# Router logits of token blocks 0 and 1 computed on VectorE instead of TensorE

### Which function is being tuned?

```python
x = attention(q, k, v, lam)                      # (1536, 512)
h = x @ w_in                                     # 512 -> 2048
x = np.maximum(0.01 * h, h) @ w_out              # 2048 -> 512
logits = x @ w_gate + modality_bias[modality_id] # 512 -> 8
e_idx = np.argmax(logits, axis=1)
gate_w = softmax(logits)[arange(N), e_idx]
for e in range(8):
    mask = e_idx == e
    out[mask] = gate_w[mask, None] * (np.maximum(x[mask] @ w1[e], 0) @ w2[e])
```

### Which lines change?

The gate weights are loaded at the start, transposed on TensorE (4 transposes), copied by ScalarE and written to DRAM. Once attention is over they are read back to all 128 partitions as `wg_b` (8 x 512 float32 each, 2 MB in all). In blocks 1 and 2, VectorE makes the logits of the block before with one multiply-and-accumulate over 128 x 512 for each tile and expert: 4 tiles x 8 experts = 32 for a block, four in each of slices 0 to 7, two of these between the leaky ReLU and the low part of the same slice. TensorE's transposes and logits of blocks 0 and 1 are gone, and so are VectorE's copies to `x2T`. `route` moves from slice 3 to slice 8, `ranks` from behind slice 2 to behind slice 8, the scatter of slots four slices later. `x2_sb` has four slots for blocks 0 and 1. The last block's logits stay on TensorE.

```diff
@@ SyncE
             load_qk(1, 1)
+            sp.dma_start(wg[:], w_gate.rearrange("(c p) e -> p c e", p=P)).then_inc(s_wg, 16)
             sp.wait_ge(s_pow, 1)
             sp.dma_start(pow_d, pw[:]).then_inc(s_pow_d, 16)
...
             sp.wait_ge(s_xl, CHUNKS + 2)
+            sp.wait_ge(s_wgd, 16)
+            sp.dma_start(wg_b[:].rearrange("p e d -> p (e d)"), bass.AP(tensor=wgt_d.tensor, offset=0, ap=[[0, P], [1, E * DM]])
+                         ).then_inc(s_wgb, 16)
@@ GpSimd
-                for lo, hi in ((1, FC1 // 4), (FC1 // 4, FC1 // 2 - tail)):
+                for lo, hi in ((1, 6), (6, FC1 // 2 - tail)):
...
                     if lo == 1:
                         scatter_slots(t - 1)
@@ ScalarE
+            act.wait_ge(s_wgt, 1)
+            nc.scalar.activation(wgT[:], bank(7)[0:E, :], ACT.Copy).then_inc(s_wgc, 1)
+            act.wait_ge(s_wgc, 1)
+            act.dma_start(wgt_d, wgT[:]).then_inc(s_wgd, 16)
             for n in range(LEAD - 1):
                 attn(n, out_bank(n))
...
                     n = TPB * t + i
-                    if n >= X2R:
-                        act.wait_ge(s_x2t, n - X2R + 1)
-                        act.wait_ge(s_x2st[n % X2R], 16 * (n // X2R))
+                    old = [m for m in range(n) if x2_at(m) == x2_at(n)]
+                    if old:
+                        act.wait_ge(s_x2st[x2_at(n)], 16 * x2_count(old[-1]))
+                        if old[-1] < BY_DVE:
+                            act.wait_ge(s_vlg, E * (old[-1] + 1))
...
@@ VectorE
-            def leaky(n, r):
+            def leaky(n, r, between=None):
                 dve.wait_ge(s_hc, n + 1)
                 nc.vector.scalar_tensor_tensor(out=act_f[:, r, :], in0=bank(HID + r), scalar=0.01,
                                                in1=act_f[:, r, :], op0=ALU.mult, op1=ALU.max).then_inc(s_g, 1)
+                if between is not None:
+                    vector_logits(*between)
                 dve.wait_ge(s_gh, n + 1)
...
+            def vector_logits(n, e):
+
+                dve.wait_ge(s_x2, n + 1)
+                dve.wait_ge(s_wgb, 16)
+                for k in range(e, e + 2):
+                    if n > 0 or k > 0:
+                        dve.wait_ge(s_vlg, E * n + k)
+                    nc.vector.scalar_tensor_tensor(out=junk[:], in0=x2_sb[:, x2_at(n), :], scalar=1.0, in1=wg_b[:, k, :],
+                                                   op0=ALU.mult, op1=ALU.mult, accum_out=lg[:, n % TPB, k:k + 1]).then_inc(s_vlg, 1)
...
-                    for i in range(3):
-                        turned(t - 1, i)
-                        leaky(n0 + i, i % 2)
-                    turned(t - 1, 3)
-                    route(t - 1)
-                    gates(t - 1)
-                    leaky(n0 + 3, 1)
-                    slots(t - 1)
...
+                for i in range(FC2):
+                    n = TPB * (t - 1) + i // 2
+                    e = i % 2 * 4
+                    leaky(n0 + i, i % 2, between=(n, e))
+                    vector_logits(n, e + 2)
+                for i in range(FC2, FC1):
...
+                    leaky(n0 + i, i % 2)
+                    if i == FC2:
+                        route(t - 1)
+                    if i == FC2 + 2:
+                        gates(t - 1)
+                        slots(t - 1)
...
@@ TensorE
                 if n == 0:
+                    pe.wait_ge(s_wg, 16)
+                    for c in range(DC):
+                        mm = nc.tensor.transpose(bank(7)[0:E, c * P:(c + 1) * P], wg[:, c, :], ident[:])
+                    mm.then_inc(s_wgt, 1)
+                    pe.wait_ge(s_wgc, 1)
                     warm(WARM[1])
...
-                if t > 0:
-                    turn(t - 1, 0)
-                    layer1(n0 + 1, 1, t)
-                    logits(t - 1, 0)
-                    turn(t - 1, 1)
-                    pe.wait_ge(s_x2, TPB * t)
-                    layer2(n0, 0, first=True)
-                    logits(t - 1, 1)
-                    turn(t - 1, 2)
-                    layer1(n0 + 2, 0, t)
-                    logits(t - 1, 2)
-                    turn(t - 1, 3)
-                    layer2(n0 + 1, 1)
-                    logits(t - 1, 3)
-                    layer1(n0 + 3, 1, t)
-                    layer2(n0 + 2, 0)
-                    ranks(t - 1)
+                layer1(n0 + 1, 1, t)
+                pe.wait_ge(s_x2, TPB * t)
+                layer2(n0, 0, first=True)
...
+                with pe.Fori(1, 5) as j:
+                    pair(j)
+                ranks(t - 1)
+                with pe.Fori(5, FC1 // 2 - tail) as j:
+                    pair(j)
```

More of the change, by code:

```diff
@@ L62, in sem @@
             return ctx.enter_context(nc.semaphore(name))
+        wgt_d = nc.dram_tensor("wgt_d", [E, DM], F32).ap()
         pow_d = nc.dram_tensor("pow_d", [H, PWW], F32).ap()
@@ L112, in fused_program @@
         zrow = place("zrow", [1, DM], F32)
+        wgT = place("wgT", [E, DM], F32)
         place = Placer(share_off, share_off + SHARE)
@@ L118, in fused_program @@
         he_lo = place("he_lo", [P, FC2, P], F32R)
+        wg_b = Placer(share_off, place.off)("wg_b", [P, E, DM], F32)
+        junk = Placer(place.off, place.off + DM * 4)("junk", [P, DM], F32)
         xg = place("xg", [P, DM], F32)
@@ L170, in fused_program, with x2_at, x2_count @@
         act_lo = place("act_lo", [P, 2, BLK], F32R)
-        x2_sb = place("x2_sb", [P, X2R, DM], F32)
+        x2_off = place.off
+        place("x2_ring", [P, X2R, DM], F32)
         x2T = place("x2T", [P, 2, DC, P], F32)
+        x2_sb = Placer(x2_off, place.off)("x2_sb", [P, X2R + 2, DM], F32)
+        BY_DVE = TPB * (BLOCKS - 1)
+        def x2_at(n):
+            return n % TPB if n < BY_DVE else n % X2R
+        def x2_count(n):
+            return sum(x2_at(m) == x2_at(n) for m in range(n + 1))
+        X2_LAST = [max(n for n in range(CHUNKS) if x2_at(n) == i) for i in range(TPB)]
         ident = sb("ident", [P, P], F32)
@@ L306, in fused_program @@
         s_x2 = sem("x2_copied")
-        s_x2st = [sem(f"x2_stored{i}") for i in range(X2R)]
+        s_x2st = [sem(f"x2_stored{i}") for i in range(TPB)]
+        s_wg = sem("gate_weights_loaded")
+        s_wgt = sem("gate_weights_transposed")
+        s_wgc = sem("gate_weights_copied")
+        s_wgd = sem("gate_weights_in_dram")
+        s_wgb = sem("gate_weights_spread")
+        s_vlg = sem("logits_by_vector")
         s_x2t = sem("x2_transposed")
@@ L394, in _ @@
             load_qk(1, 1)
+            with nc.allow_non_contiguous_dma(reason="small router inputs"):
+                sp.dma_start(wg[:], w_gate.rearrange("(c p) e -> p c e", p=P)).then_inc(s_wg, 16)
             sp.wait_ge(s_pow, 1)
@@ L449, in _ @@
                              modality.bitcast(I32).rearrange("(t p two) -> p t two", p=P, two=2)).then_inc(s_in, 16)
-                sp.dma_start(wg[:], w_gate.rearrange("(c p) e -> p c e", p=P)).then_inc(s_in, 16)
             sp.dma_start(mb[:].rearrange("p a b -> p (a b)"),
@@ L482, in _ @@
                     sp.wait_ge(s_x2, n + 1)
-                    sp.dma_start(x2_d[n * P:(n + 1) * P, :], x2_sb[:, n % X2R, :]).then_inc(s_x2st[n % X2R], 16)
+                    sp.dma_start(x2_d[n * P:(n + 1) * P, :], x2_sb[:, x2_at(n), :]).then_inc(s_x2st[x2_at(n)], 16)
             sp.wait_ge(s_tile, TPB)
-            sp.wait_ge(s_x2t, CHUNKS)
-            for i in range(X2R):
-                sp.wait_ge(s_x2st[i], 16 * CHUNKS // X2R)
+            sp.wait_ge(s_x2t, TPB)
+            for i in range(TPB):
+                sp.wait_ge(s_x2st[i], 16 * x2_count(X2_LAST[i]))
             sp.wait_ge(s_tab, 1)
@@ L665, in _ @@
                         early_rows_clear()
-            for i in range(X2R):
-                pool.wait_ge(s_x2st[i], 16 * len(range(i, TPB * (BLOCKS - 1), X2R)))
+            for i in range(TPB):
+                pool.wait_ge(s_x2st[i], 16 * (BLOCKS - 1))
             pool.wait_ge(s_chain, 8)
@@ L821, in _ @@
                     step(t, 2)
-                    exponentials(t - 1)
                     step(t, 3)
@@ L826, in _ @@
                 if t > 0:
[L827 to L832, removed]
+                    for lo, hi in ((2, 4),) if tail else ((2, 5), (5, mid)):
+                        with act.Fori(lo, hi) as j:
+                            for u in range(2):
+                                n = j * 2 + (FC1 * t + u)
+                                hidden(n, u)
+                                split_in(n + 2, (j * 2 + (u + 2)) % FC1, u)
+                                split_out(n + 1, (j * 2 + (u + 1)) % FC1, 1 - u)
+                        if hi == 5:
+                            exponentials(t - 1)
                 if tail:
@@ L844, in _ @@
                         nc.scalar.activation(we_hi[:, f, :], we_raw[:, 0, f, :], ACT.Copy).then_inc(s_fh, 1)
+                        if i == FC2 + 1:
+                            exponentials(t - 1)
                     rows(0)
@@ L851, in _ @@
```

(100 more changed lines are left out.)

### What does the profiler show before the change?

The page is one execution under the profiler, slowest core; times in us unless marked ns, Lnnn a source line. Parts: engine busy times, 40 slices in busy tenths (PEclk is TensorE's granted clock), DMA queues, the critical chain, the costliest instruction groups (busy, mean ns, idle before and its releaser), DMA issues.

```text
span 518.3 us, 8805 instructions
## 1 busy us (share of the span) xinstructions
PE 497.0 (96%) x2974; PEld 403.8 (78%) x2975; DVE 192.4 (37%) x413; ACT 181.1 (35%) x309; POOL 205.2 (40%) x221
## 2 busy tenths in 40 slices
PE   7899999999999999999999999999897999999993
PEld 6778888888778888887888888887785888888850
DVE  4533332333334532222462366648211274222110
ACT  1233333334343444453443565521321282222210
POOL 2874654554315338443435755313120144111101
PEclk9999999999999999999999999999998999999997
DMA  6954434321020260001800000210372115888600
GB/s 205 405 225 162 164 123 155 132 96 35 0 82 1 83 242 0 0 0 73 332 1 1 2 0 0 76 64 24 103 271 72 41 41 201 256 279 263 196 1 20
DMA packets 24395, 57.36 MB, mean 111 GB/s; under 512 B 8247, under 2 KB 9919, under 8 KB 24368
## 3 DMA queue, kind: packets, MB, share of 16 engines
q1 hardware_dynamic: 18944, 50.23, 28.2%
q0 software_dynamic: 2544, 6.77, 3.9%
q10 hardware_dynamic: 2880, 0.02, 0.3%
HBM read 50.59 MB, written 6.61 MB: 110 GB/s over the span
## 4 chain that ended last, share of the span: by engine, by line
PE 88%; DVE 4%; DMA 3%; ACT 1%; issue 1%; ACTq 1%; POOL 0%; SPq 0%; POOLq 0%; DVEq 0%
PE psum L1381 9%; PE psum L1389 8%; PE psum L1391 8%; PE psum L1390 8%; PE psum L1383 8%; PE psum L1382 8%; PE psum L1470 4%; PE psum L1450 4%; PE psum L1472 4%; PE psum L1471 4%; PE psum L1452 4%; PE psum L1451 4%; PE psum L1344 2%; PE psum L1339 2%; PE psum L1322 2%; PE psum L1460 2%
## 5 line engine op out<-in xcount | busy, mean ns | idle before, releaser
L592 POOL TENSOR_TENSOR wi_lo<-wd_raw,wi_hi 128x512 fp32r<-128x512 f32 x48 | 62.1, 1294 | 145.0 <-ACT wi_hi L749 144.9
L1381 PE MATMUL psum<-xT,wi_lo 128*128 128x512 f32 x192 | 77.3, 402 | 0.0
L1389 PE MATMUL psum<-wo_hi,act_lo 128*128 128x512 f32 x192 | 75.7, 394 | 1.2 <-DVE act_lo L1009 1.2
L1383 PE MATMUL psum<-xT,wi_hi 128*128 128x512 f32 x192 | 75.0, 391 | 0.0
L1382 PE MATMUL psum<-xT,wi_hi 128*128 128x512 f32 x192 | 74.9, 390 | 0.0
L1391 PE MATMUL psum<-wo_hi,act_hi 128*128 128x512 f32 x192 | 74.8, 390 | 0.0
L1390 PE MATMUL psum<-wo_lo,act_hi 128*128 128x512 f32 x192 | 74.7, 389 | 0.0
L1006 DVE SCALAR_TENSOR_TENSOR act_f<-psum,act_f 128x512 f32<-128x512 f32 x48 | 33.1, 689 | 97.1 <-ACT act_f L767 96.6
L597 POOL TENSOR_TENSOR wo_lo<-wd_raw,wo_hi 128x512 fp32r<-128x512 f32 x48 | 61.9, 1289 | 2.7 <-ACT wo_hi L754 2.7
L767 ACT ACTIVATE act_f<-psum 128x512 f32<-128x512 f32 x48 | 28.6, 597 | 97.3 <-PE psum L1383 97.3
L1009 DVE TENSOR_TENSOR act_lo<-act_f,act_hi 128x512 fp32r<-128x512 f32 x48 | 33.8, 704 | 33.5 <-ACT act_hi L769 33.5
(11 more groups left out here) (203 smaller groups left out, 731.3 us busy)
## 6 DMA issues: line engine op xcount, KB each, us to landing
we_raw<-w_exp SPq DMA_DIRECT2D x48, 512.0 KB, 4.6
wd_raw<-w_dense SPq DMA_DIRECT2D x16, 512.0 KB, 5.6
qk_in<-attn_qk SPq DMA_DIRECT2D x10, 512.0 KB, 3.4
kv_in<-attn_kv SPq DMA_DIRECT2D x10, 512.0 KB, 3.4
x_d<-x_sb SPq DMA_DIRECT2D x12, 256.0 KB, 2.6
qk_more<-attn_qk SPq DMA_DIRECT2D x2, 512.0 KB, 6.8
kv_more<-attn_kv SPq DMA_DIRECT2D x2, 512.0 KB, 7.5
decay_mask<-pow_d SPq DMA_DIRECT2D x2, 256.0 KB, 4.0
```

The costliest lines, as they stand in the source:

```text
L592: nc.gpsimd.tensor_tensor(wi_lo[:, r, :], dense_raw(f, 0), wi_hi[:, r, :].bitcast(F32), ALU.subtract).then_inc(s_wil, 1)
L1381: nc.tensor.matmul(h, w_lo, hi, start=(c == 0), stop=False)
L1383: mm = nc.tensor.matmul(h, w_hi, hi, start=False, stop=(c == DC - 1))
L1389: nc.tensor.matmul(bank(ACC + i), lo, wo_hi[:, r, :], start=first, stop=False)
```

### How fast was the old version?

| what | value |
|---|---|
| time, median of 3 runs | 521.01 us (519.86 to 523.29) |
| the profiled execution: its own time, its span | 520.04 us, 518.3 us |
| TensorE (PE) busy | 497.0 us, 96% of the span |
| VectorE (DVE) busy | 192.4 us, 37% |
| ScalarE (ACT) busy | 181.1 us, 35% |
| GpSimd (POOL) busy | 205.2 us, 40% |
| TensorE in the chain that ended last | 88% |
| mean granted TensorE clock | 0.991 |
| transposes of x2 tiles, all three blocks | 48, first at 149.2 us, last at 339.2 us |
| logits matmul records, all three blocks | 96, first at 152.4 us, last at 342.4 us |

### What was expected?

TensorE, busy 96% of the span, was taken to bound the kernel; -10.3 - 1.2 + 1.8 + 3 + 0.5 = -6.2 us summed to 514.8 us. Expected 514.5 us, 80% range 509 to 520.

### What happened to the run time?

Change in run time: +2.0%.

| | kernel before | changed kernel |
|---|---|---|
| time, median of 4 runs | 522.15 us (519.86 to 524.15) | 532.60 us (529.29 to 533.74) |
| ratio, 95% interval | 1 | 1.0195 (1.0148 to 1.0243) |
| the profiled execution: time, span | 520.04 us, 518.3 us | 533.74 us, 532.0 us |
| from block 0's first x2 copy to block 1's | 94.30 us | 98.82 us |
| from block 1's first x2 copy to block 2's | 91.26 us | 97.45 us |

The changed kernel is slower by 1.95%. In the profiled executions 10.7 of the 13.7 us lie in blocks 1 and 2, the two stages from which TensorE work was taken. The first fence has lines of the page of the changed kernel: busy time, the chain that ended last, groups of instructions, a DMA issue.

A forecast was written before the change was run, and what follows sets the result against it.

The forecast's parts named there:

- - 10.3: TensorE, blocks 1 and 2: eight tiles' transposes and logits leave, 1.3 us for each tile, 10.3 us saved.
- - 1.2: TensorE waits: the 0.8 us for act_lo at block 1's start goes, with about 0.4 us of smaller ones.
- + 1.8: First slices of blocks 1 and 2: no slack for VectorE's added work, about 0.9 us of waiting in each block.
- + 3: Block 1: gate weights' spread lands at 153 to 154 us, VectorE wants it at 150.8; TensorE loses about 3 us.
- It fits: VectorE slice, blocks 1 and 2: multiply-accumulates 2.8 us beside 1.4 us for leaky ReLU and low part, within 5.4 us.
- The spread: After attention, from 145.3 us: 2 MB of gate weights take 7 to 9 us; TensorE loses about 3 us in block 1.
- the 3.9 forecast for block 1's first slice: Block 1's first slice: about 0.9 us of waiting without slack, and about 3 us more for the late spread.
- the forecast 0.9: First slice of each of blocks 1 and 2: no slack for VectorE's added work, about 0.9 us of waiting.
- The start: Kernel start: earlier load and transposes of the gate weights mostly fall into waits, costing 0.5 us.
- The way to the other side: Blocks 1 and 2: multiply-accumulate of 1.1 us or more, VectorE's slice outlasts TensorE's, late spread; about 524 us; slower by over 1%: 0.08.

The follow-up runs named there:

- the start alone: Kernel before, plus only loading the gate weights early, transposing, copying and writing them to DRAM; no spread, logits stay on TensorE: 520.67 us, ratio 0.9997.

### Why was the prediction wrong?

It forecast 514.5 us and faster; the changed kernel took 532.6 us and was slower by 1.95%. The direction was wrong.

- **Main cause of the measured outcome.** Each multiply-accumulate of the change reads both operands from SBUF while GpSimd subtracts from SBUF as well, and the two exclude each other. 30 of the 64 took 1.65 to 1.78 us in place of 0.69, and VectorE's slice became 5.95 us against TensorE's 5.44. In block 2 VectorE set the pace for eight slices; in block 1 a long first wait of TensorE's, told below, hid most of it. With one operand read from PSUM and nothing else of VectorE's work changed, all 64 took 0.69 us, and blocks 1 and 2 were 8.7 us shorter (9.6 us, and the ratio to the kernel before 0.9978 in place of 1.0151, when the gate weights' spread had been split first). By its own terms the forecast has 178.9 us for the two blocks (185.56 - 10.3 - 1.2 + 1.8 + 3); they took 196.27 us, so this is about half of the 17.4 us between.
- **The step that failed.** The prediction priced a multiply-accumulate at the 0.69 us of the leaky ReLU's instruction, so that four of them and VectorE's other work made 4.2 us in a slice of 5.4: "It fits." The operation taken as like reads one operand from PSUM, and this makes the difference: with both in SBUF they took 1.17 us in the mean. The trace of before had the right price in other rows: a low part of the expert weights, 128x1024 with both operands in SBUF, took 2.23 us beside GpSimd's subtractions at 300.35 us and 1.23 us before they began at 294.91. 0.7 us is what such an instruction costs alone, and in each slice GpSimd's two subtractions stood beside two of the four.
- **The spread.** "I estimate 7 to 9 us, so it lands at 153 to 154 ... about 3 us more in block 1." The mechanism was right and the size was off: it took 10.7 us and landed at 158.2 us, TensorE stood 5.9 us instead of the 3.9 forecast for block 1's first slice, and then ran twelve products in 4.39 us instead of 2.72 at a lowered clock, which the forecast did not have. With the same 2 MB in four DMAs, each waited for only when needed, the wait was 0.73 us and block 1 4.1 us shorter (5.1 us with the operand in PSUM).
- **What it left out.** The decision moved from slice 3 to 8, and with it the slot scatter from the middle of the block to behind slice 11. The prediction saw no cost in this. Four indirect DMAs in a row made GpSimd's subtractions pile up, VectorE's act_lo took 4.80 us in block 1 and 5.58 us in block 2 in place of 0.69, and TensorE waited behind it. With the other two costs removed, sending the scatters one by one in block 1 and two by two in block 2 took another 4.7 us off the two blocks (182.52 to 177.84 us). Sent one by one in block 2 as well, they ended so late that TensorE stood 5.6 us for the first expert's rows, and all was lost again. The late decision had used up the slack of a chain that ends at TensorE.
- **What was right.** TensorE's removed work was real gain: with the three costs out, blocks 1 and 2 take 177.84 us where the kernel before takes 185.56, 7.7 us less (6.7 us against a second kernel with the same work in these blocks, 184.55), and the whole is 1.55% (0.9 to 2.2%) faster than the kernel before, from three executions. The 10.3 us forecast for it are not all there: VectorE's order costs a wait of 0.73 us at the start of each block, near the forecast 0.9, where the kernel before had 0.79 in block 1 alone; two waits late in block 2 take 1.2 us, and the rest is within the 1 us to which a block's length is known. The start, forecast at 0.5 us, is too small to be seen (ratio 0.9997 with the start alone).
- **The way to the other side** was named: a multiply-accumulate of 1.1 us or more, a slice of 5.8 us or more and a late spread, 524 us. It is what happened (1.17 us, 5.95 us, 10.7 us), and slower by over 1% got a chance of 8% and a price that lacked the scatter and the clock behind a long wait.

### What carries over to other kernels?

Before work is moved to VectorE, look at where both its operands lie and at what GpSimd does in the same microseconds; the price is that of a row with the same places of operands beside the same neighbour, not that of the same operation. One operand in PSUM took the work out of GpSimd's way here, for two PSUM banks and 0.6 us of ScalarE for each tile. When a decision moves later, follow everything that hangs on it to its end: where its work on another engine piles up, and when its result is first needed. Split a large load that is waited for at once, so that its first part can be used when it lands. And where two delays stand in one stage, one can hide the other: taking out the first then shows less than it cost.

### What did the runs show that was not expected?

- Who gets the next turn between VectorE and GpSimd isn't settled by who waits longest. At 172.10 us VectorE's waiting instruction got its turn between two subtractions; in such a slice each multiply-accumulate paid about 1 us and each subtraction 0.4 to 0.5. At 231.33 us act_lo let three further subtractions by, 1.25 us apart, and took 4.80 us; the same happened in four profiled kernels with the late scatter sent all at once, 4.79 to 4.80 us in block 1 and 5.56 to 5.58 us in block 2. In the kernel before a similar pile held act_lo for only 1.13 us (297.96 us). Why was not tried.
- An indirect DMA issued by GpSimd did not hold VectorE: act_lo took 0.69 us at 310.19 us, with both operands in SBUF, while a scatter ran from 310.07 to 311.03 (the kernel with the operand in PSUM and the spread in four). It is the subtractions behind such DMAs that did.
- The 2 MB spread took 10.7 and 9.3 us as one DMA. As four of 0.5 MB a median part landed after 6.2 to 6.4 us in four traces, and VectorE waited for none of them.
- A wait costs more than its length. Behind 5.94 us of idle time TensorE's next twelve products took 1.7 us more, behind 4.61 us of it 1.4 us more. Behind 2.14 us of it, in block 2, it ran on at full clock for about 1 us and then at the lower level for eight products (0.43 us apart instead of 0.23).
